# Which engines split the last two weight matrices, and when: an attention block with two feed-forward layers on one core

## The chip, the cores and the metric

The kernel runs on one core of one Trainium2 chip. The metric is the device time of one execution in microseconds (us). The core has five engines that each work through their own instruction list in order and meet through semaphores: TensorE (PE in the profile, PEld for its weight loads), VectorE (DVE), ScalarE (ACT), GpSimd (POOL) and SyncE (SP), which here only starts transfers.

## The reference

Inputs are `q`, `k` and `v` (4 batches, 8 heads, 576 positions, 64 wide) and four weight matrices. What is computed, in short:

```python
out_d = attention over positions averaged by 4 (144 of them), repeated 4 times
out_local = attention with mask |i - j| < 4
x = out_d + out_local, heads side by side             # 2304 tokens x 512
h = x @ w_in;  g = h / (1 + exp(-h));  x = g @ w_out   # 512 -> 2048 -> 512
h = x @ w_in;  g = h if h > 0 else exp(h) - 1;  y = g @ w_out
```

All of it is in float32. Each weight matrix holds 512 x 2048 numbers.

## The kernel before

**Float32 products out of float16 halves.** Every operand of the large matrix products is split into a high half, the value scaled by a power of two and rounded to float16, and a low half, the scaled value minus the high half. A product is three float16 matmuls (high by high, high by low, low by high). So each of the four weights (numbered 0 to 3 in the code, the change's "first" to "fourth") is loaded as float32 into a staging place and turned into halves before it is used. Per weight there are 8 chunks of 128 x 1024 numbers, and five kinds of steps:

- an upper bound of each chunk's row (a maximum by `dve_weight_max` on VectorE or a sum of absolute values by `act_weight_sum` on ScalarE), then `dve_weight_top` over the 8 chunks;
- a turn and a spread across partitions on TensorE (`pe_weight_turn`, `pe_weight_spread`) with `dve_weight_row` and `dve_weight_scale` between and behind them: the power of two;
- `act_weight_scaled`: the chunk times the power of two, in place, on ScalarE (L525);
- `dve_weight_hi`: a float16 copy of it, on VectorE (L532);
- `pool_weight_lo`: scaled chunk minus high half, on GpSimd (L549).

The halves of chunk c are written where chunk c-1 was staged, so the high half of chunk c waits until the low half of chunk c-1 is done (`w_lo`).

**Stages.** A start stage computes attention for the first four head pairs and splits weight 0. Then come eight tiles of 288 tokens of layer one (`tile`, t = 0 to 7). A tile has 32 *places*: in places 0 to 15, the hidden phase, TensorE computes a strip of 128 hidden columns each (`pe_hidden`, L638, 12 matmuls), ScalarE takes a tanh (L648), VectorE gates (`dve_gate1`, L665), ScalarE writes the high half of the gated strip (L655) and VectorE the low half (`dve_low`, L675). In places 16 to 31, the output phase, TensorE computes four output blocks d = 0 to 3 (`pe_out1`, L691, 48 matmuls each), which VectorE scales and stores (`dve_out1`, L702). Blocks and strips alternate between two PSUM banks: block d = 2 waits for `dve_out1` of d = 0, block 3 for that of 1; strip 0 of the next tile waits for `dve_out1` of d = 2 and strip 1 for that of d = 3. The next tile's input is prepared in the output phase too: `dve_x_max` (L587), `pe_x_total` (L545, behind block d = 2 in TensorE's list, in tile 7 behind d = 0), then `dve_split`, ten VectorE steps in a row (L595 to L614), the last of which ends the wait of the next tile's first strip.

Tiles 0 to 5 also carry the attention for the remaining head pairs, a step each two places; tiles 6 and 7 carry none. Weight 1 is split in tile 0, weight 2 in tile 6 and weight 3 in tile 7. Lists of places say at which place of a tile an engine takes a weight step: `SCALED_AT`, `HI_AT`, `LO_AT` (GpSimd, only in tile 0; in tiles 6 and 7 GpSimd has nothing else and just takes its steps as they come) and `MAX_AT`, by which VectorE takes the maxima of weight 2 in tile 5 and those of weight 3 in tile 6. A weight step at a place stands behind that place's other work on its engine. Then follow six tiles of 384 tokens of layer two (L638, L739), which use weights 2 and 3 and carry no weight work.

## Time and profile before

| | us |
|---|---|
| median of 3 runs (lowest, highest) | 965.77 (965.43, 967.0) |
| the profiled execution | 963.48 |
| its span | 961.6 |

The profile is one execution. Its page lists the busy time of each engine, and the trace behind it can be asked for the instructions of an engine in order of time, for groups of like instructions, for waits and for stretches of time. In a row by time, the first number is when it started, the second how long it lasted; like instructions that follow each other are one row with a count, and a bracket at the end gives the idle time of the engine just before and the instruction whose end released it. Matmuls overlap by a modelled tail of 0.16 us, so a TensorE row seems to end that much after the next one starts.

### The profile page before, as it was taken

The page shows a single profiled execution, that of the slowest core. Times are in us where ns is not written, and L with a number is a line of the kernel's source. Part 1 is how long each engine was busy: PE and PEld are TensorE (multiplying, and loading weights), DVE is VectorE, ACT ScalarE, POOL GpSimd, SP SyncE. Part 2 cuts the span into 40 slices and gives each one's busy share as a digit, 9 for nine tenths or more (in the row PEclk, how much of TensorE's full clock was granted, in tenths as well). Part 3 has the DMA queues.
Part 4 walks back from the last instruction along what each step waited for, and adds up shares of the span by engine and source line. Part 5 has one row for each costly group of instructions (what it writes and reads, how often), then busy time and mean ns, then how long its engine had stood idle before and what let it go on. Part 6 is the DMA issues. An engine that isn't in the chain of part 4 may idle for free.

```text
span 961.6 us, 18743 instructions
## 1 busy us (share of the span) xinstructions
PE 907.1 (94%) x6759; PEld 599.5 (62%) x6759; DVE 562.1 (58%) x1255; ACT 417.0 (43%) x1203; POOL 170.4 (18%) x172
## 2 busy tenths in 40 slices
PE   4876789999999999999998979999999999999998
PEld 2554567777777777777776656546455455554553
DVE  4895795847647467476686754617347154373450
ACT  2684761743617436164260614416236063271440
POOL 3356452221212202121042240000000000000000
PEclk8877999999999999999999989999999999999999
DMA  8544201110111101100400000000000000000000
GB/s 262 188 154 151 110 15 51 39 51 13 50 50 37 50 13 50 50 0 0 175 2 1 1 1 1 2 33 1 12 22 0 22 11 11 22 0 22 12 1 33
DMA packets 16269, 41.32 MB, mean 43 GB/s; under 512 B 1792, under 2 KB 1792, under 8 KB 16224
## 3 DMA queue, kind: packets, MB, share of 16 engines
q1 hardware_dynamic: 16224, 40.72, 12.6%
q8 instruction: 28, 0.46, 0.2%
q14 instruction: 17, 0.14, 0.0%
HBM read 36.00 MB, written 4.72 MB: 42 GB/s over the span
## 4 chain that ended last, share of the span: by engine, by line
PE 82%; DVE 10%; ACT 3%; issue 2%; POOL 2%; DMA 1%; SPq 0%; DVEq 0%; ACTq 0%
PE psum L638 35%; PE psum L739 19%; PE psum L691 17%; DVE g_words L675 3%; PE psum L298 2%; PE psum L256 2%; PE psum L274 2%; DMA slots<-in_v_rows 1%; POOL slots L549 1%; PE psum L440 1%; DVE w_max L493 1%; PE psum L244 1%; PE psum L292 1%; DVE slots L532 1%; DVE gs L665 1%
## 5 line engine op out<-in xcount | busy, mean ns | idle before, releaser
L638 PE MATMUL psum<-xs_words,slots 128*128 128x288 f16 (+1 forms) x2688 | 394.7, 305 | 11.8 <-DVE gs L665 7.1
L638 PEld LDWEIGHTS psum<-xs_words,slots 128*128 128x128 f16 x2688 | 259.1, 98 | 130.3 <-DVE gs L665 7.7
L691 PE MATMUL psum<-g_words,slots 128*128 128x288 f16 x1536 | 204.5, 289 | 0.0
L739 PE MATMUL psum<-slots,g_words 128*128 128x512 f16 x864 | 188.1, 379 | 0.0
L691 PEld LDWEIGHTS psum<-g_words,slots 128*128 128x128 f16 x1536 | 148.4, 99 | 40.2
L739 PEld LDWEIGHTS psum<-slots,g_words 128*128 128x128 f16 x864 | 84.6, 98 | 100.1
L378 POOL TENSOR_TENSOR slots<-slots,stat 96x408 f32<-96x408 f32 (+1 forms) x80 | 64.3, 804 | 292.6 <-DVE stat L371 292.6
L648 ACT ACTIVATE act<-psum,x_scl 128x288 f32<-128x288 f32 x64 | 32.0, 500 | 154.7 <-PE psum L638 154.7
L711 ACT ACTIVATE slots<-psum,x_scl 128x384 f32<-128x384 f32 x96 | 55.8, 581 | 87.6 <-PE psum L638 87.6
L675 DVE SCALAR_TENSOR_TENSOR g_words<-gs,g_words 128x288 f16<-128x288 f32 x128 | 86.9, 679 | 0.0
L549 POOL TENSOR_TENSOR slots<-slots 128x1024 f16<-128x1024 f32 x32 | 68.4, 2139 | 95.2 <-DVE slots L532 95.2
L748 ACT ACTIVATE slots<-psum,x_scl 128x512 f32<-128x512 f32 x18 | 12.4, 687 | 165.0 <-PE psum L739 165.0
L720 DVE TENSOR_SCALAR slots<-slots 128x384 f32<-128x384 f32 x96 | 34.6, 360 | 81.0 <-ACT slots L711 81.0
L389 ACT ACTIVATE prob_t<-psum 102x384 f32<-102x384 f32 (+1 forms) x80 | 36.2, 452 | 88.2 <-PE psum L274 54.3
L356 ACT ACTIVATE slots<-g_words,stat 96x102 f32<-96x102 f32 x192 | 70.1, 369 | 8.0 <-DVE stat L339 8.0
L726 DVE SCALAR_TENSOR_TENSOR slots<-slots,x_scl 128x384 f32<-128x384 f32 x96 | 59.3, 618 | 11.7 <-ACT g_words L655 0.5
L655 ACT ACTIVATE g_words<-gs 128x288 f16<-128x288 f32 x128 | 55.7, 435 | 5.8 <-DVE gs L665 5.6
L675 DVE SCALAR_TENSOR_TENSOR g_words<-slots,g_words 128x384 f16<-128x384 f32 x96 | 52.9, 551 | 0.0
L665 DVE SCALAR_TENSOR_TENSOR gs<-xs_words,psum 128x288 f32<-128x288 f32 x64 | 29.0, 454 | 40.6 <-ACT xs_words L648 39.8
L655 ACT ACTIVATE g_words<-slots 128x384 f16<-128x384 f32 x96 | 50.2, 523 | 2.6 <-DVE slots L726 2.6
L595 DVE TENSOR_SCALAR x_scl<-psum 128x1 int32<-128x1 int32 x14 | 2.2, 154 | 83.4 <-PE psum L545 83.4
L712 ACT ACTIVATE slots<-psum 128x384 f32<-128x384 f32 x96 | 46.3, 483 | 0.0
(74 smaller groups left out, 821.8 us busy)
## 6 DMA issues: line engine op xcount, KB each, us to landing
slots<-in_w_in SPq DMA_DIRECT2D x16, 512.0 KB, 9.4
slots<-in_w_out SPq DMA_DIRECT2D x16, 512.0 KB, 7.8
slots<-in_v_win SPq DMA_DIRECT2D x16, 306.0 KB
slots<-in_k_t SPq DMA_DIRECT2D x16, 291.0 KB, 3.1
slots<-in_q_t SPq DMA_DIRECT2D x16, 288.0 KB, 2.8
slots<-in_v_rows SPq DMA_DIRECT2D x32, 144.0 KB
out<-slots SPq DMA_DIRECT2D x18, 256.0 KB, 2.0
```

The costliest lines, as they stand in the source:

```text
L356: last = act.activation(prob[0:QB, s % 2, KW * n:KW * n + KW], s_sb[0:QB, s % 2, n, :], ACT.Exp, bias=stat[0:QB, s % 2, 0, n:n + 1], accum ...
L378: pool.tensor_tensor(own, own, stat[0:rows, s % 2, 3, 0:n].unsqueeze(2).broadcast_to([rows, n, w]), ALU.mult).then_inc(normed, 1)
L549: pool.tensor_tensor(half(i, 1, c), stage(i, c), half(i, 0, c), ALU.subtract).then_inc(w_lo, 1)
L638: mm = pe.matmul(dst, w[:, a, f // FG, c, P * (f % FG):P * (f % FG) + P], xs[:, b, c, :], start=(c == 0 and (a, b) == (0, 0)), stop=(c == ...
L655: act.activation(g[:, 0, f, :], gs[:, f % 2, :], ACT.Copy, scale=HSHIFT / 2 if layer == 0 else 1.0).then_inc(g_hi, 1)
L665: dve.scalar_tensor_tensor(out=gs1[:, f % 2, :], in0=act1[f % 2], scalar=1.0, in1=psum[:, h_bank1[f % 2], 0:TILE1], op0=ALU.add, op1=ALU.m ...
L675: dve.scalar_tensor_tensor(out=g[:, 1, f, :], in0=gs[:, f % 2, :], scalar=HSHIFT / 2 if layer == 0 else 1.0, in1=g[:, 0, f, :], op0=ALU.mu ...
L691: mm = pe.matmul(dst, w_out1_parts[:, a, d, f // (FC // 2), f % (FC // 2), :], g1[:, b, f, :], start=(f == 0 and (a, b) == (0, 0)), stop=( ...
L711: act.activation(act2[:, f % 2, :], src, ACT.Exp, scale=x_col(HINV)).then_inc(acted, 1)
L712: act.activation(rel2[:, f % 2, :], src, ACT.Relu, scale=HSHIFT).then_inc(acted, 1)
L726: dve.scalar_tensor_tensor(out=gs2[:, f % 2, :], in0=own, scalar=x_col(GSCL), in1=rel2[:, f % 2, :], op0=ALU.mult, op1=ALU.add).then_inc(h ...
L739: mm = pe.matmul(dst, g2[:, b, f, P * o:P * o + P], w_out2_parts[:, a, f // FG, f % FG, :], start=(f == 0 and (a, b) == (0, 0)), stop=(f = ...
```

## The change

The steps of weights 2 and 3 change engines and places; those of weight 1 keep their engines and change places.

- Bounds of weights 2 and 3: sums on ScalarE (`act_weight_sum`), no longer maxima on VectorE. Those of weight 2 are taken in tile 5's output phase and those of weight 3 in tile 6's (`SUM_AT`). The sum's full-size output goes to a new buffer `unused`, and each sum waits for the one before it.
- Weights 2 and 3: one ScalarE step `act_weight_hi` scales the staged chunk and writes the float16 high half; one VectorE step `dve_weight_lo` multiplies the staged chunk by the scale and subtracts the high half. Both now stand in the output phases only, of tile 6 for weight 2 and of tile 7 for weight 3 (`HI_AT`, `DVE_LO_AT`). GpSimd has no step of these weights.
- Weight 1 in tile 0: scaled copies, high halves and low halves stand at other places (`SCALED_AT`, `DVE_HI_AT`, `POOL_LO_AT`).
- The first pooling of attention inputs for tile 0 (`dve_pool`) stands before `dve_x_max` at the end of the start stage instead of at tile 0's head. ScalarE's list has tile 5 written out behind its loop.

```diff
@@ -143,6 +143,7 @@
         ones = sb("ones", [P, P])
         ident = sb("ident", [P, P])
         w_top = sb("w_top", [P, 4])
+        unused = sb("unused", [P, CW], F16)
...
@@ -517,8 +518,30 @@
         def act_weight_sum(act, i, c):
 
             act.wait_ge(w_in[i][c], 16)
-            act.activation(g_words[:, CW * (c % 4):CW * (c % 4 + 1)], stage(i, c), ACT.Abs,
+            if c + i > 1:
+                act.wait_ge(w_chunk_max, WCH * i + c)
+            act.activation(unused[:, :], stage(i, c), ACT.Abs,
                            accum_out=w_max[:, i, c:c + 1]).then_inc(w_chunk_max, 1)
+
+        def act_weight_hi(act, i, c):
+            act.wait_ge(w_scale_steps, 3 * i + 3)
+            if i:
+                act.wait_ge(w_lo, WCH * i + c)
+            act.activation(half(i, 0, c), stage(i, c), ACT.Copy,
+                           scale=w_scl[:, i, WSCALE:WSCALE + 1]).then_inc(w_hi, 1)
...
             act.wait_ge(w_scale_steps, 3 * i + 3)
@@ -531,31 +554,23 @@
                 dve.wait_ge(w_lo, WCH * i + c)
             dve.tensor_copy(half(i, 0, c), stage(i, c)).then_inc(w_hi, 1)
...
         def pool_weight_lo(pool, i, c):
             pool.wait_ge(w_hi, WCH * i + c + 1)
             pool.tensor_tensor(half(i, 1, c), stage(i, c), half(i, 0, c), ALU.subtract).then_inc(w_lo, 1)
 
+        def dve_weight_lo(dve, i, c):
+            dve.wait_ge(w_hi, WCH * i + c + 1)
+            dve.scalar_tensor_tensor(out=half(i, 1, c), in0=stage(i, c), scalar=w_scl[:, i, WSCALE:WSCALE + 1],
 
         ROW_AT, SCALE_AT = 1, 3
-        SCALED_AT = {1: [3 + c for c in range(WCH)]}
-        SCALED_AT[2] = SCALED_AT[3] = [5, 8, 11, 14, 16, 17, 18, 19]
-        HI_AT = {1: [4 + 2 * c for c in range(WCH)]}
-        HI_AT[2] = HI_AT[3] = [9 + 2 * c for c in range(WCH)]
-        LO_AT = [5 + 2 * c for c in range(WCH)]
-        MAX_AT = {2: [17, 19, 21, 23, 25, 28, 29, 30], 3: [16, 18, 20, 22, 24, 25, 26, 27]}
+        SUM_AT = {2: [17, 19, 21, 23, 25, 27, 28, 29], 3: [17 + 2 * c for c in range(WCH)]}
+        SCALED_AT = [4, 6, 8, 10, 13, 15, 17, 19]
+        DVE_HI_AT = [5, 7, 9, 11, 14, 16, 18, 20]
+        HI_AT = {2: [16 + 2 * c for c in range(WCH)], 3: [16 + c for c in range(WCH)]}
+        POOL_LO_AT = [6, 8, 10, 12, 15, 17, 19, 21]
+        DVE_LO_AT = {2: [16, 17, 20, 21, 24, 25, 28, 29], 3: [16, 17, 20, 21, 22, 24, 25, 26]}
@@ -564,12 +579,18 @@
                 dve_weight_row(dve, i)
             if place == SCALE_AT:
                 dve_weight_scale(dve, i)
-            if place in HI_AT[i]:
-                dve_weight_hi(dve, i, HI_AT[i].index(place))
-
-        def act_weight_at(act, i, place):
-            if i is not None and place in SCALED_AT[i]:
-                act_weight_scaled(act, i, SCALED_AT[i].index(place))
+            if i == 1 and place in DVE_HI_AT:
+                dve_weight_hi(dve, 1, DVE_HI_AT.index(place))
+            if i > 1 and place in DVE_LO_AT[i]:
+                dve_weight_lo(dve, i, DVE_LO_AT[i].index(place))
+
+        def act_weight_at(act, i, next_i, place):
+            if i == 1 and place in SCALED_AT:
+                act_weight_scaled(act, 1, SCALED_AT.index(place))
+            if i in HI_AT and place in HI_AT[i]:
+                act_weight_hi(act, i, HI_AT[i].index(place))
+            if next_i is not None and place in SUM_AT[next_i]:
+                act_weight_sum(act, next_i, SUM_AT[next_i].index(place))
@@ -895,13 +916,14 @@
                     dve_weight_scale(dve, 0)
                 if k in HI_SLOTS:
                     dve_weight_hi(dve, 0, HI_SLOTS.index(k))
+            dve_pool(dve, 4, 0, False)
             dve.wait_ge(o_used, START)
             dve_x_max(dve, 0, 0, 0)
             dve_split(dve, 0, 0, 0)
             dve_weight_top(dve, 1)
 
             def tile(t, attention, weight=None, next_weight=None, last=False):
-                if attention:
+                if attention and weight is None:
                     dve_pool(dve, 2 * t + 4, 0, False)
                 for f in range(FC):
                     dve_gate1(dve, t, f)
@@ -916,8 +938,6 @@
                         for k, half_slot in slots_in(attention, place):
                             slot_dve(dve, 2 * t + 4, k, SEG, half_slot)
                         dve_weight_at(dve, weight, place)
-                        if next_weight is not None and place in MAX_AT[next_weight]:
...
-            def tile(t, attention, weight=None):
...
             tile(0, True, 1)
-            with act.Fori(1, ATT_TILES) as t:
+            with act.Fori(1, ATT_TILES - 1) as t:
                 tile(t, True)
-            tile(ATT_TILES, False, 2)
+            tile(ATT_TILES - 1, True, None, 2)
+            tile(ATT_TILES, False, 2, 3)
...
@@ -1033,18 +1054,14 @@
 
                     if weight is not None and place < 2 * (WCH - len(LO_SLOTS)) and place % 2 == 0:
                         pool_weight_lo(pool, 0, len(LO_SLOTS) + place // 2)
-                    if weight is not None and place in LO_AT:
-                        pool_weight_lo(pool, weight, LO_AT.index(place))
+                    if weight is not None and place in POOL_LO_AT:
+                        pool_weight_lo(pool, weight, POOL_LO_AT.index(place))
                     for k, half in slots_in(True, place):
                         slot_pool(pool, 2 * t + 4, k, SEG, half)
 
             segment(0, 1)
             with pool.Fori(1, ATT_TILES) as t:
                 segment(t)
-            for c in range(WCH):
-                pool_weight_lo(pool, 2, c)
-            for c in range(WCH):
-                pool_weight_lo(pool, 3, c)
```

Three TensorE helper functions are moved in the file with their text unchanged.

## Rows read from the trace of the kernel before

**Rows 1.** the page, part 1: busy time of each engine

```profile
PE 907.1 (94%) x6759; PEld 599.5 (62%) x6759; DVE 562.1 (58%) x1255; ACT 417.0 (43%) x1203; POOL 170.4 (18%) x172
```

**Rows 2.** TensorE by time, tiles 6 and 7: start, us, what, idle before

```profile
467.95 1.63 PE L638 MATMUL psum<-xs_words,slots 128*128 128x288 f16 x12
...
473.95 15.01 PE L638 MATMUL psum<-xs_words,slots 128*128 128x288 f16 x120
...
489.93 3.11 PE L638 MATMUL psum<-xs_words,slots 128*128 128x288 f16 x24 [0.97 <-DVE gs L665]
...
495.49 17.80 PE L691 MATMUL psum<-g_words,slots 128*128 128x288 f16 x144
...
517.57 0.59 PE L545 MATMUL psum<-x_scl,ones 128*128 128x1 f32 x2 [4.27 <-DVE x_scl L587]
...
525.21 1.63 PE L638 MATMUL psum<-xs_words,slots 128*128 128x288 f16 x12
...
551.84 6.04 PE L691 MATMUL psum<-g_words,slots 128*128 128x288 f16 x48
...
563.36 0.59 PE L545 MATMUL psum<-x_scl,ones 128*128 128x1 f32 x2 [5.47 <-DVE x_scl L587]
...
583.74 6.50 PE L638 MATMUL psum<-xs_words,slots 128*128 128x384 f16 x39
```

**Rows 3.** VectorE, then GpSimd, by time, hidden phase of tile 6

```profile
487.04 2.24 DVE L675 SCALAR_TENSOR_TENSOR g_words<-gs,g_words 128x288 f16<-128x288 f32 x1
...
486.84 2.13 POOL L549 TENSOR_TENSOR slots<-slots 128x1024 f16<-128x1024 f32 x1 [34.20 <-DVE slots L532]
```

**Rows 4.** VectorE by time, output phases of tiles 6 and 7

```profile
511.67 4.59 DVE L493 TENSOR_REDUCE w_max<-slots 128x1 f32<-128x1024 f32 x4
...
516.17 1.34 DVE L587 TENSOR_REDUCE x_scl<-x_all 128x1 f32<-128x1152 f32 x1
...
520.98 1.12 DVE L614 SCALAR_TENSOR_TENSOR xs_words<-x_all,x_scl,xs_words 128x864 f16<-128x864 f32 x1
...
561.56 1.74 DVE L587 TENSOR_REDUCE x_scl<-x_all 128x1 f32<-128x1536 f32 x1
...
567.22 1.42 DVE L614 SCALAR_TENSOR_TENSOR xs_words<-x_all,x_scl,xs_words 128x1152 f16<-128x1152 f32 x1
```

**Rows 5.** stretches: us, busy time of each engine, granted clock, DMA share, GB/s

```profile
438.88:467.95 29.07, 29.07 (x272) 22.71 (x271) 20.81 (x45) 7.07 (x30) 3.25 (x4) 1.00 0.26 97
...
517.57:525.21 7.64, 7.64 (x51) 5.74 (x51) 4.14 (x11) 0.00 (x0) 0.00 (x0) 0.79 0.01 2
```

**Rows 6.** groups by line and shape: xcount, busy, mean ns, idle before

```profile
L614 DVE SCALAR_TENSOR_TENSOR xs_words<-x_all,x_scl,xs_words 128x864 f16<-128x864 f32 x4 | 4.5, 1119 | 0.1
...
L614 DVE SCALAR_TENSOR_TENSOR xs_words<-x_all,x_scl,xs_words 128x1152 f16<-128x1152 f32 x2 | 2.8, 1418 | 0.1
...
L525 ACT ACTIVATE slots<-slots,w_scl 128x1024 f32<-128x1024 f32 x32 | 35.8, 1138 | 3.2 <-DVE w_scl L515 3.2
...
L520 ACT ACTIVATE g_words<-slots 128x1024 f32<-128x1024 f32 x8 | 8.4, 1046 | 0.0
...
L648 ACT ACTIVATE act<-psum,x_scl 128x288 f32<-128x288 f32 x64 | 32.0, 500 | 154.7 <-PE psum L638 154.7
...
L665 DVE SCALAR_TENSOR_TENSOR gs<-act,psum 128x288 f32<-128x288 f32 x64 | 28.8, 450 | 16.8 <-ACT act L648 16.7
...
L309 DVE TENSOR_REDUCE slots<-slots 128x144 f32<-128x576 f32 x16 | 11.9, 744 | 4.0 <-DMA slots<-in_k_t 3.4 <-issue 0.6
```

**Rows 7.** VectorE, then TensorE, by time, end of the start stage

```profile
82.02 1.35 DVE L587 TENSOR_REDUCE x_scl<-x_all 128x1 f32<-128x1152 f32 x1
...
84.71 0.28 PE L545 MATMUL psum<-x_scl,ones 128*128 128x1 f32 x2
```

**Rows 8.** ScalarE by time in tile 0, then one row of waits, 90 to 165 us

```profile
102.19 1.15 ACT L525 ACTIVATE slots<-slots,w_scl 128x1024 f32<-128x1024 f32 x1 [1.84 <-DVE w_scl L515]
...
PE psum L638 <- DVE gs L665: 3.2, 5, 1.0
```

More of the change, by code:

```diff
@@ L519, in act_weight_sum @@
             act.wait_ge(w_in[i][c], 16)
-            act.activation(g_words[:, CW * (c % 4):CW * (c % 4 + 1)], stage(i, c), ACT.Abs,
+            if c + i > 1:
+                act.wait_ge(w_chunk_max, WCH * i + c)
+            act.activation(unused[:, :], stage(i, c), ACT.Abs,
                            accum_out=w_max[:, i, c:c + 1]).then_inc(w_chunk_max, 1)
-        def act_weight_scaled(act, i, c):
+        def act_weight_hi(act, i, c):
             act.wait_ge(w_scale_steps, 3 * i + 3)
-            act.activation(stage(i, c), stage(i, c), ACT.Copy,
-                           scale=w_scl[:, i, WSCALE:WSCALE + 1]).then_inc(w_scaled, 1)
-        def dve_weight_hi(dve, i, c):
-            dve.wait_ge(w_scaled, WCH * i + c + 1)
             if i:
-                dve.wait_ge(w_lo, WCH * i + c)
-            dve.tensor_copy(half(i, 0, c), stage(i, c)).then_inc(w_hi, 1)
+                act.wait_ge(w_lo, WCH * i + c)
+            act.activation(half(i, 0, c), stage(i, c), ACT.Copy,
+                           scale=w_scl[:, i, WSCALE:WSCALE + 1]).then_inc(w_hi, 1)
         def pe_weight_turn(pe, i):
@@ L545, in pe_x_total, with act_weight_scaled, dve_weight_hi @@
             pe.matmul(total, ones[:, :], x_col(XMAX), start=True, stop=True).then_inc(x_all_max, 1)
+        def act_weight_scaled(act, i, c):
+            act.wait_ge(w_scale_steps, 3 * i + 3)
+            act.activation(stage(i, c), stage(i, c), ACT.Copy,
+                           scale=w_scl[:, i, WSCALE:WSCALE + 1]).then_inc(w_scaled, 1)
+        def dve_weight_hi(dve, i, c):
+            dve.wait_ge(w_scaled, WCH * i + c + 1)
+            if i:
+                dve.wait_ge(w_lo, WCH * i + c)
+            dve.tensor_copy(half(i, 0, c), stage(i, c)).then_inc(w_hi, 1)
         def pool_weight_lo(pool, i, c):
@@ L549, in pool_weight_lo @@
             pool.tensor_tensor(half(i, 1, c), stage(i, c), half(i, 0, c), ALU.subtract).then_inc(w_lo, 1)
+        def dve_weight_lo(dve, i, c):
+            dve.wait_ge(w_hi, WCH * i + c + 1)
+            dve.scalar_tensor_tensor(out=half(i, 1, c), in0=stage(i, c), scalar=w_scl[:, i, WSCALE:WSCALE + 1],
+                                     in1=half(i, 0, c), op0=ALU.mult, op1=ALU.subtract).then_inc(w_lo, 1)
         ROW_AT, SCALE_AT = 1, 3
[L553 to L558 removed]
+        SUM_AT = {2: [17, 19, 21, 23, 25, 27, 28, 29], 3: [17 + 2 * c for c in range(WCH)]}
[4 more added lines that the diff above has]
+        DVE_LO_AT = {2: [16, 17, 20, 21, 24, 25, 28, 29], 3: [16, 17, 20, 21, 22, 24, 25, 26]}
         def dve_weight_at(dve, i, place):
@@ L918, in tile @@
                         dve_weight_at(dve, weight, place)
-                        if next_weight is not None and place in MAX_AT[next_weight]:
-                            dve_weight_max(dve, next_weight, MAX_AT[next_weight].index(place))
                     splits = d == (0 if last else 2)
@@ L967, in _, with tile @@
                     act_weight_sum(act, 1, SUM_SLOTS.index(k))
-            def tile(t, attention, weight=None):
+            def tile(t, attention, weight=None, next_weight=None):
                 for f in range(FC):
@@ L975, in tile @@
                         slot_act(act, 2 * t + 4, k, SEG, half)
-                    act_weight_at(act, weight, f)
+                    act_weight_at(act, weight, next_weight, f)
                 act_high(act, 0, t, FC - 1)
@@ L980, in tile @@
                         slot_act(act, 2 * t + 4, k, SEG, half)
-                    act_weight_at(act, weight, place)
+                    act_weight_at(act, weight, next_weight, place)
             tile(0, True, 1)
-            with act.Fori(1, ATT_TILES) as t:
+            with act.Fori(1, ATT_TILES - 1) as t:
                 tile(t, True)
-            tile(ATT_TILES, False, 2)
+            tile(ATT_TILES - 1, True, None, 2)
+            tile(ATT_TILES, False, 2, 3)
             tile(NT1 - 1, False, 3)
```

## Prediction

> **What bounds the kernel now.** I read the busy shares first: TensorE is busy for 907 of 961.6 us [rows 1], so a change pays only where TensorE stands still or runs slowly. Next I read TensorE in order of time for tiles 6 and 7, where weights 2 and 3 are split [rows 2]. The reader should look at the brackets. A hidden phase runs at full pace for ten strips (120 matmuls in 15.01 us, 1.5 us a strip) while ScalarE already scales two chunks beside it; so without VectorE's and GpSimd's steps it is TensorE's own pace. Then it stops for 0.97 us on the gate, and again four strips' work later; tile 7 repeats the pair, so four such stops. The output phase runs 144 matmuls in 17.80 us, then stops 4.27 us in tile 6; in tile 7 it stops 5.47 us already after the first block. Both stops end with the maximum of the next tile's input (L587).
>
> Two causes are seen on the other engines. While GpSimd makes a low half for 2.13 us, VectorE's `dve_low` beside it takes 2.24 us [rows 3]; it began 0.20 us after GpSimd and ended 0.31 after it, and its gates queue behind it. In the output phase four maxima of weight 3 (4.59 us) stand in VectorE's list ahead of L587 [rows 4]; in tile 7 it is the high halves, each waiting for GpSimd, that stand there. A long stop also costs clock: in the 7.64 us after tile 6's stop the granted clock averages 0.79 of full speed [rows 5], between the levels of 2.4 and 1.2 GHz, and 48 matmuls need 7.64 less the exchange's 0.4, 7.2 us, instead of a third of 17.64 (17.80 less the tail), 5.88.
>
> So tile 6 lasts 525.21 - 467.95 = 57.3 us and tile 7 583.74 - 525.21 = 58.5 us [rows 2].
>
> **Part 1, hidden phases of tiles 6 and 7.** High and low halves leave them, GpSimd has no step there, and ScalarE's scaled copies go as well. The four stops go. Each costs 0.97 plus the modelled tail of 0.16. Tile 7's hidden phase lasted 551.84 - 525.21 = 26.6 us [rows 2]; without its pair it is 24.4, the turn and spread of the bound still in it. I take 24.4 for both tiles.
>
> **Part 2, one round of high and low half.** Now ScalarE writes the high half and VectorE the low half, and the next high half waits for this low half: a chain that crosses engines twice a chunk. The high half is shaped as the scaled copy, with a narrower output: 1.14 us [rows 6]. The low half is the two-input form of `dve_split`: 1119 ns at 864 columns and 1418 at 1152, so 1.04 ns a column and 1.28 us at 1024 [rows 6]. Two crossings cost about 0.1 together (the maximum ends at 517.51, TensorE answers at 517.57 [rows 4, 2]). A round is 2.5 us. The trace has no crossing chain of just these two engines; the ends I keep are 2.3 (each step 0.1 shorter) and 3.0.
>
> The Trainium skill ("VectorE: DVE Perf Modes", the section on the TRN2 errata) gives a float32 two-input step (columns + 151) / 0.96 ns, an estimate of 1.22 us at 1024. At 1152 columns it would give 1.36 where the row has 1.42, so the row's figure stands. By the page the sum below would be some 0.9 us better.
>
> **Part 3, output phase of tile 6.** Times count from its first matmul. The last strip's tanh (0.50), gate (0.45) and high half (about the same) come first [rows 6], with the hand-overs 1.6 us (an estimate from these). Six rounds stand ahead of L587: 1.6 + 15.0 = 16.6; L587 takes 1.34 [rows 4], so TensorE gets its answer at 18.0. It finishes block 2 at 17.64, so the stop shrinks from 4.27 to 0.4. The exchange of the maximum on TensorE (0.59 less the tail [rows 2]) brings 18.4, block 3 ends at 24.3. From the exchange's start to the end of `dve_split` was 520.98 + 1.12 - 517.57 = 4.53 us [rows 4, 2]: 22.5. Then come the last two low halves, which VectorE's list puts behind it: 23.8, and a round later 26.3; `dve_out1` of block 3 stands behind them: 26.8. TensorE needs its bank for strip 1 of tile 7 at 25.9: a new stop of 1.0. ScalarE's sums of weight 3 (1.05 each and a short read [rows 6]) fit into ScalarE's half of each round, so they cost nothing while a round is over 2.3.
> Tile 6 becomes 24.4 + 24.3 = 48.7, **8.6 less**.
>
> **Part 4, tile 7.** Hidden: 24.4 + 1.0 = 25.4, **1.2 less**. Output: 1.6 and two rounds, 6.6; L587 there 1.74 [rows 4], 8.4. Block 0 is done at 5.9: a stop of 2.5 instead of 5.47. TensorE goes on at 8.8 and could end at 26.5. `dve_split` ends 5.28 after the exchange (567.22 + 1.42 - 563.36 [rows 4, 2]): 13.7. One low half whose high half is ready, 15.0, two rounds, 20.0: `dve_out1` of block 1 is done at 20.5 and block 3 starts at 20.6 anyway. Three more rounds: 27.5, and 28.0 with `dve_out1` of block 2, for which layer two's first strip waits. A fall of the clock after the 2.5 us stop would add up to 1.3 (what it cost in tile 6) to TensorE's 26.5 and stays hidden behind this 28.0. Before, 583.74 - 551.84 = 31.9: **3.9 less**. Parts 3 and 4 give 13.7.
>
> **Part 5, sums of weight 2 in tile 5.** VectorE loses eight maxima there; ScalarE gets eight sums, 8 x 1.2 us with the read, and is busy for only 7.07 of the phase's 29.07 us [rows 5]. Four lie between attention steps and four behind the last. Their cost is nothing while an exponential never comes due during a sum; if every one of the first four is late by a sum, 4.8 us. The wait of each sum for the one before finds it done, in the start stage as well.
>
> **Part 6, start stage and tile 0.** `dve_pool` is two reductions of 0.74 (the row of L309 stands for both [rows 6]), at most 1.5 us ahead of L587, which ended at 83.37 and TensorE asked at 84.71 [rows 7]: its cover is the warming matmuls ahead of the exchange, and 0 to 0.1 us is left (1.5 if they were gone). The moved steps of weight 1 can only act on the 3.2 us, in five waits, that TensorE stood on gates in tile 0 [rows 8], 4.0 with the tails. One of these is seen to go: the first scaled copy stood ahead of a tanh and held ScalarE for 1.84 us for the scale [rows 8]; it now stands a place later, behind attention's exponentials. High halves now follow attention's VectorE steps and low halves follow attention's GpSimd step instead of leading it. Against it: as many low halves still run against `dve_low`. Bounds: 1.5 us worse (one more low half in the output phase, each can hold VectorE for some 1.8) and 4.0 better. I take 2.5, nearer the upper end, since the scaled copy's stop is the one that certainly goes and the later ones stem from the same order.
>
> **Sum.** 13.7 + 2.5 = 16.2. Against the profiled execution's own 963.48 (1.9 of it outside the span): 947.3. The median lies 2.3 above that execution: **949.6**.
>
> **Rivals.** (a) *Tile 0 gives nothing*: then 952.1. The Trainium skill ("SBUF — State Buffer", Who interferes with whom) says that a VectorE step with two SBUF inputs and a GpSimd step that reads SBUF exclude each other for a whole instruction, whichever starts first. By that rule the eight low halves of weight 1 cost the same blocked time wherever they stand; the 2.24 against 2.13 us of rows 3 agrees. The order, not the blocked time, is what I count on. Chance 0.2.
> (b) *Rounds of 3.0 us.* What for: the two engines have not been seen in such a chain. Against: ScalarE's steps of this size keep 1.14 throughout [rows 6]. Seven rounds lie on the path of each tile: 14 x 0.5 = 7 worse, 956.6. Chance 0.1.
> (c) *Attention held by the sums* of part 5: 949.6 + 4.8 = 954.4. Chance 0.04.
> (d) *Slower than before*: the crossing chain becomes the bound of both output phases. It decides from 16.2 / 14 = 1.16 us more per round, at 3.7 us; at 4.0 it would be 970.6. A step stretched as `dve_low` is beside GpSimd would do it; but GpSimd has no work there, which is why I give it 0.05.
> (e) *Better*: 2.3 us a round gives 2.8 more, and all 4.0 of tile 0 gives 1.5 more: 945.3. Chance 0.11.
> (f) *The hidden phases don't speed up* because something else holds them: 4.5 us are lost, 954.1. The ten strips at full pace speak against it. Chance 0.02.
> My forecast has 0.48.
>
> **Range and chances.** From 945.0, just below (e), to 956.0: this leaves out (d) and most of (b), under 0.2. Anything within 0.2% (about 1.9 us, what a measurement of this kernel can tell from no change) needs a round between 3.5 and 3.8 us: 0.02, taken from (d). Faster 0.95, same 0.02, slower 0.03.
>
> **What would show it.** Right: no bracket on L638 with the gate in tiles 6 and 7; no `dve_low` (L675) over 1 us there; high and low half alternating at 2.5 us; stops of about 0.4 (tile 6) and 2.5 us (tile 7) ahead of L545 and one of 1.0 at tile 7's second strip; layer two's first strip about 16 us earlier; 16 GpSimd low halves instead of 32; tile 0 ending 2.5 us earlier. Wrong: rounds over 3 us, or a stop in tile 5 that ends on an exponential.

## The result and the profile after

The changed kernel takes **952.35 us** (median of 4 runs, 950.88 to 953.12) beside 965.83 for the kernel before in the same set: 13.5 us less, a ratio of 0.986 (95% interval 0.984 to 0.987). The forecast was 949.6, the range 945.0 to 956.0.

Its profiled run took 952.83 us, with a span of 951.0. The table cuts both spans at the start of the first strip of each tile, as rows 2 do for tiles 6 and 7.

| us | before | after |
|---|---|---|
| up to the first strip of tile 0 | 88.96 | 93.04 |
| tile 0 | 74.86 | 74.30 |
| tiles 1 to 5 | 304.13 | 304.07 |
| tile 6 | 57.26 | 48.47 |
| tile 7 | 58.53 | 53.21 |
| layer two to the end | 377.88 | 377.88 |

So tiles 6 and 7 gave 14.1 us, and in this pair of executions 3.5 us were lost ahead of tile 1. On the page, TensorE is as busy as in [rows 1]; VectorE and GpSimd have less to do and ScalarE more:

```profile
PE 906.7 (95%) x6759; PEld 600.4 (63%) x6759; DVE 547.2 (58%) x1239; ACT 435.9 (46%) x1235; POOL 136.5 (14%) x156
```

TensorE of the changed kernel by time, tiles 6 and 7 (start, us, what; in brackets the idle time before), to be laid beside [rows 2]:

```profile
476.50 19.27 PE L659 MATMUL psum<-xs_words,slots 128*128 128x288 f16 x156
495.61 17.80 PE L712 MATMUL psum<-g_words,slots 128*128 128x288 f16 x144
513.76 0.38 PE L544 MATMUL psum<-x_scl,ones 128*128 128x1 f32 x2 [0.35 <-DVE x_scl L608]
...
522.40 0.27 PE L535 MATMUL psum<-ident,w_max 128*1 128x128 f32 x1 [0.89 <-DVE w_max L499]
...
526.03 19.27 PE L659 MATMUL psum<-xs_words,slots 128*128 128x288 f16 x156
...
553.44 0.38 PE L544 MATMUL psum<-x_scl,ones 128*128 128x1 f32 x2 [2.26 <-DVE x_scl L608]
553.68 17.80 PE L712 MATMUL psum<-g_words,slots 128*128 128x288 f16 x144
573.09 2.11 PE L659 MATMUL psum<-xs_words,slots 128*128 128x384 f16 x12 [1.61 <-DVE x_all L723]
```

The hidden phases run 156 of their 192 matmuls in one piece, with no stop on the gate. The stops of 4.27 and 5.47 us have become 0.35 and 2.26, and two more, 0.89 and 1.61, stand at the beginnings of tile 7 and of layer two. The 0.89 ends with `dve_weight_top` (L499), which VectorE runs right behind the `dve_out1` of block 3.

A round by time, ScalarE and then VectorE (same columns), in tile 6:

```profile
499.73 1.15 ACT L530 ACTIVATE slots<-slots,w_scl 128x1024 f16<-128x1024 f32 x1 [0.37 <-DVE slots L563]
500.78 1.04 ACT L523 ACTIVATE unused<-slots 128x1024 f16<-128x1024 f32 x1
501.73 0.19 ACT L523 ACTIVATION_READ_ACCUMULATOR unused<-slots 128x1 f32 x1
502.29 1.15 ACT L530 ACTIVATE slots<-slots,w_scl 128x1024 f16<-128x1024 f32 x1 [0.37 <-DVE slots L563]
...
500.91 1.28 DVE L563 SCALAR_TENSOR_TENSOR slots<-slots,w_scl 128x1024 f16<-128x1024 f32 x1 [1.28 <-ACT slots L530]
```

A round is 502.29 - 499.73 = 2.56 us: the high half 1.15, the low half 1.28, and hand-overs. ScalarE's sum lies wholly inside it, with 0.37 us to spare; VectorE sits idle for half of each round. By the groups, the sizes hold for all sixteen chunks (busy, mean ns, idle before):

```profile
L563 DVE SCALAR_TENSOR_TENSOR slots<-slots,w_scl 128x1024 f16<-128x1024 f32 x16 | 20.5, 1284 | 14.9 <-ACT slots L530 14.9
L530 ACT ACTIVATE slots<-slots,w_scl 128x1024 f16<-128x1024 f32 x16 | 18.3, 1146 | 22.2 <-DVE slots L563 22.2
```

Tile 0 gained almost nothing, 0.56 us in this pair. VectorE and GpSimd by time there:

```profile
112.12 2.64 DVE L696 SCALAR_TENSOR_TENSOR g_words<-gs,g_words 128x288 f16<-128x288 f32 x1
...
111.31 1.05 POOL L379 TENSOR_TENSOR slots<-slots,stat 72x288 f32<-72x288 f32 x1 [4.31 <-DVE stat L372]
112.32 2.12 POOL L559 TENSOR_TENSOR slots<-slots 128x1024 f16<-128x1024 f32 x1
```

The row of TensorE's waits that stood in [rows 8] (us in total, times, longest) now reads as the first row here; the second is the only other stop of more than 0.3 us in the tile behind its first strip:

```profile
PE psum L659 <- DVE gs L686: 5.9, 6, 2.3
PE psum L293 <- DVE x_all L414: 0.6, 1, 0.6
```

GpSimd's low half (L559) now starts right behind the attention step's normalisation (L379), and VectorE's `dve_low` (L696, 0.45 us when alone) takes 2.64 us beside it. TensorE stands 5.9 us on gates instead of 3.2. Yet the tile is no longer than before, because TensorE's stops on attention's steps have shrunk. In the kernel before, tile 0 had these besides the row of [rows 8], and tiles 1 to 5 have no such stop:

```profile
PE psum L292 <- DVE slots L400: 2.1, 1, 2.1
PE psum L292 <- DVE x_all L413: 1.2, 1, 1.2
PE psum L298 <- DVE x_all L413: 1.1, 2, 0.8
```

They add up to 4.4 us, and now 0.6 is left. Most of them had the same cause as the stops on gates. Here is the longest, VectorE and then TensorE by time; GpSimd's low half L549 ran from 112.62 to 114.74 us, and VectorE came to attention's L400 late:

```profile
112.35 2.71 DVE L675 SCALAR_TENSOR_TENSOR g_words<-gs,g_words 128x288 f16<-128x288 f32 x1
...
116.73 0.47 PE L292 MATMUL psum<-prob_t,slots 72*64 72x72 f32 x8 [2.07 <-DVE slots L400]
```

Three `dve_low` in tile 0 took over 2 us before, and an attention stop follows each of them; five take over 2 us now.

The end of the start stage, TensorE and VectorE by time:

```profile
84.78 2.25 PE L441 MATMUL psum<-ident 128*128 128x256 f16 x19
87.98 0.35 PE L544 MATMUL psum<-x_scl,ones 128*128 128x1 f32 x2 [0.95 <-DVE x_scl L608]
93.04 0.90 PE L659 MATMUL psum<-xs_words,slots 128*128 128x288 f16 x3 [3.81 <-DVE xs_words L635]
...
90.00 2.98 DVE L635 SCALAR_TENSOR_TENSOR xs_words<-x_all,x_scl,xs_words 128x288 f16<-128x288 f32 x1
```

The stretch of the warming matmuls (L441, matmuls of a constant whose result nobody uses), with the granted clock third from the end (columns as in [rows 5]):

```profile
84.70:87.10 2.40, 2.33 (x23) 1.77 (x19) 2.20 (x4) 1.73 (x4) 2.40 (x2) 1.00 0.01 3
```

The warming matmuls, which were to cover the two pooled sums, took 2.25 us at the full granted clock (1.00). In the kernel before they took 3.36, and this is the row of that stretch there:

```profile
81.50:84.90 3.40, 3.40 (x24) 2.63 (x23) 1.71 (x2) 1.19 (x4) 3.40 (x4) 0.66 0.00 0
```

### The profile page after: what moved, and what is told of

It reads as the page before. It is cut to its first block, busy times and chain, and to the rows that moved or that the text cites. A ratio compares the mean times of both kernels' runs of the same rounds, so it can differ in the third digit from the quotient of the medians.

```text
span 951.0 us, 18738 instructions
## 1 busy us (share of the span) xinstructions
PE 906.7 (95%) x6759; PEld 600.4 (63%) x6759; DVE 547.2 (58%) x1239; ACT 435.9 (46%) x1235; POOL 136.5 (14%) x156
## 3 DMA queue, kind: packets, MB, share of 16 engines
q1 hardware_dynamic: 16224, 40.72, 12.8%
## 4 chain that ended last, share of the span: by engine, by line
PE 83%; DVE 9%; ACT 3%; issue 2%; DMA 2%; POOL 0%; SPq 0%; DVEq 0%; ACTq 0%
PE psum L659 38%; PE psum L760 20%; PE psum L712 15%; PE psum L299 2%; PE psum L257 2%; DVE slots L563 2%; DVE g_words L696 2%; ACT slots L530 2%; PE psum L275 2%; DMA slots<-in_v_rows 2%; PE psum L441 1%; PE psum L293 1%; PE psum L245 1%; DVE slots L555 1%; DVE xs_words L635 1%
## 5 line engine op out<-in xcount | busy, mean ns | idle before, releaser
L659 PE MATMUL psum<-xs_words,slots 128*128 128x288 f16 (+1 forms) x2688 | 394.6, 305 | 12.8 <-DVE gs L686 5.9
L712 PE MATMUL psum<-g_words,slots 128*128 128x288 f16 x1536 | 200.8, 286 | 0.0
L379 POOL TENSOR_TENSOR slots<-slots,stat 96x408 f32<-96x408 f32 (+1 forms) x80 | 65.0, 813 | 300.3 <-DVE stat L372 300.3
L696 DVE SCALAR_TENSOR_TENSOR g_words<-gs,g_words 128x288 f16<-128x288 f32 x128 | 77.7, 607 | 0.0
L696 DVE SCALAR_TENSOR_TENSOR g_words<-slots,g_words 128x384 f16<-128x384 f32 x96 | 53.0, 552 | 0.0
L616 DVE TENSOR_SCALAR x_scl<-psum 128x1 int32<-128x1 int32 x14 | 2.1, 153 | 82.2 <-PE psum L544 82.1
L335 DVE SCALAR_TENSOR_TENSOR g_words<-psum,slots 96x408 f32<-96x408 f32 x48 | 27.5, 573 | 26.2 <-PE psum L257 25.0
```

The lines of the kernel that those rows point to most:

```text
L379: pool.tensor_tensor(own, own, stat[0:rows, s % 2, 3, 0:n].unsqueeze(2).broadcast_to([rows, n, w]), ALU.mult).then_inc(normed, 1)
L659: mm = pe.matmul(dst, w[:, a, f // FG, c, P * (f % FG):P * (f % FG) + P], xs[:, b, c, :], start=(c == 0 and (a, b) == (0, 0)), stop=(c == ...
L696: dve.scalar_tensor_tensor(out=g[:, 1, f, :], in0=gs[:, f % 2, :], scalar=HSHIFT / 2 if layer == 0 else 1.0, in1=g[:, 0, f, :], op0=ALU.mu ...
L712: mm = pe.matmul(dst, w_out1_parts[:, a, d, f // (FC // 2), f % (FC // 2), :], g1[:, b, f, :], start=(f == 0 and (a, b) == (0, 0)), stop=( ...
```

## The experiments

The theory: the rounds of two engines, a high half on ScalarE and then its low half on VectorE, explain tiles 6 and 7; tile 0 is held by GpSimd's low half against VectorE's steps; and the pooled sums cost time where the warming matmuls are short. The rivals are named with each run. Ratios are to the kernel before in the same set of runs; of the changed kernel there were two sets, 0.9857 (952.35 us) and 0.9861 (950.9).

### The size of a round

**high_half_twice** writes each high half of the third and fourth weights a second time before the low half may start.

```diff
             act.activation(half(i, 0, c), stage(i, c), ACT.Copy,
+                           scale=w_scl[:, i, WSCALE:WSCALE + 1]).then_inc(w_hi_first, 1)
+            act.wait_ge(w_hi_first, WCH * (i - 2) + c + 1)
+            act.activation(half(i, 0, c), stage(i, c), ACT.Copy,
                            scale=w_scl[:, i, WSCALE:WSCALE + 1]).then_inc(w_hi, 1)
```

> The changed kernel, but ScalarE writes each high half of weights 2 and 3 twice, the second write behind a wait for the first, so that each round of high and low half grows by about 1.2 us (2.56 to 3.8). Theory A (the crossing chain bounds both output phases, seven rounds on the path of each tile): 14 x 1.2 = 17 us slower than the changed kernel, 969, and so a little slower than before (965.8), as the prediction's break-even of 3.7 us a round says. Rival B (TensorE's own work still covers part of the rounds): under 961.

Measured: 969.45 us, 1.0045 (1.0029 to 1.0061) of the kernel before. ScalarE, then TensorE, by time:

```profile
504.19 1.15 ACT L531 ACTIVATE slots<-slots,w_scl 128x1024 f16<-128x1024 f32 x1 [0.37 <-DVE slots L567]
...
507.93 1.15 ACT L531 ACTIVATE slots<-slots,w_scl 128x1024 f16<-128x1024 f32 x1 [0.38 <-DVE slots L567]
...
520.38 0.58 PE L548 MATMUL psum<-x_scl,ones 128*128 128x1 f32 x2 [7.43 <-DVE x_scl L612]
520.83 8.92 PE L716 MATMUL psum<-g_words,slots 128*128 128x288 f16 x48
...
590.20 2.08 PE L663 MATMUL psum<-xs_words,slots 128*128 128x384 f16 x6 [5.26 <-DVE x_all L727]
```

A round is 507.93 - 504.19 = 3.74 us, 1.18 more. The stop in tile 6 grows from 0.35 to 7.43, which is six rounds of 1.18, and the block behind it runs 48 matmuls in 8.92 us instead of 6.04, as after the long stops before the change. Tile 7's output phase grows from 27.96 to 36.42, seven rounds; its stop of 0.89 is gone. Tiles 6 and 7 together take 119.25 us instead of 101.68. Theory A said 969 us. The rounds are the bound of both phases, and just past the 3.7 us that rival (d) put down as its point the kernel is slower than before.

**stage_offset_1p5** stages both weights one and a half chunks behind their final place instead of one, so that the next high half no longer lands on the chunk whose low half is being made. Places stay. Beside the lines shown, each low half waits for the one before it, and the sums' unread output goes to space that is free at the time.

```diff
-        STAGE = [2 * WCH + 1, WCH + 1, 2 * WCH + 1, 3 * WCH + 1]
+        STAGE = [2 * WCH + 1, WCH + 1, 2 * WCH + 1.5, 3 * WCH + 1.5]
...
-                act.wait_ge(w_lo, WCH * i + c)
+                act.wait_ge(w_lo, WCH * i + (c if i == 1 else max(c - 1, 0)))
```

> The third and fourth weights are staged one and a half chunks behind their final places instead of one, so that a high half no longer overwrites the chunk whose low half is still being made: ACT's next high half runs beside VectorE's low half. Places and work stay the same (the sums' scratch moves to words that are free then). Theory A (the rounds of 2.56 us, ACT's 1.15 and VectorE's 1.28 one behind the other, make the four stops that are left in tiles 6 and 7, 0.35 + 0.89 + 2.26 + 1.61 = 5.1 us): a round takes 1.3 to 1.4 us in tile 7 and 2.4 (high half and sum on ACT) in tile 6; the stops of 0.35, 0.89 and 1.61 go, that of 2.26 falls to about 1.1; tiles 6 and 7 take 97.6 to 98.2 us instead of 101.7, and the time is 3.5 to 4.1 us below the changed kernel. Theory B (the stops come from the order of VectorE's work alone, or ACT and VectorE hold each other up when they run side by side): L563 or L530 grows, tiles 6 and 7 stay within 1 us of 101.7.

Measured: 947.09 us, 0.982 (0.9804 to 0.9836), 3.8 us below the changed kernel beside it (after_again). Tiles 6 and 7 take 97.20 us. VectorE, ScalarE and TensorE by time in tile 7:

```profile
544.61 2.61 DVE L569 SCALAR_TENSOR_TENSOR slots<-slots,w_scl 128x1024 f16<-128x1024 f32 x2 [0.66 <-ACT slots L535]
553.93 3.92 DVE L569 SCALAR_TENSOR_TENSOR slots<-slots,w_scl 128x1024 f16<-128x1024 f32 x3
...
543.37 2.17 ACT L535 ACTIVATE slots<-slots,w_scl 128x1024 f16<-128x1024 f32 x2
...
548.94 0.38 PE L549 MATMUL psum<-x_scl,ones 128*128 128x1 f32 x2 [1.10 <-DVE x_scl L614]
```

Low halves now follow each other at 1.31 us, and of the four stops only the one of 2.26 leaves more than 0.2 us, 1.10. Neither engine slows the other down: over both weights a low half still takes 1.28 us on average and a high half 1.14. The crossing was the cost, not the work.

### The maxima

**maxima_on_vector** gives the maxima of both weights back to VectorE, at the places they had before the change.

```diff
-            if next_i is not None and place in SUM_AT[next_i]:
-                act_weight_sum(act, next_i, SUM_AT[next_i].index(place))
...
+                        if next_weight is not None and place in MAX_AT[next_weight]:
+                            dve_weight_max(dve, next_weight, MAX_AT[next_weight].index(place))
```

> The changed kernel with the bounds of weights 2 and 3 as maxima on VectorE again, at the places of the kernel before; high and low halves as changed. Theory A (VectorE idles 1.28 us in each round and a maximum of 1.2 fits in; only the two maxima that share no round stand ahead of the next tile's maximum, and the last three of weight 2 hold up tile 6's start by 0.9): 3.3 us slower than the changed kernel, 955.6. Rival B (the maxima alone made the 4.27 us stop of tile 6 and bring it back whole, beside the 0.9): 957.5 or more. Rival C (the sums on ScalarE are worth nothing): 952.4.

Measured: 956.12 us, 0.9905 (0.988 to 0.9929). VectorE, then TensorE, by time in tile 6:

```profile
510.03 3.46 DVE L494 TENSOR_REDUCE w_max<-slots 128x1 f32<-128x1024 f32 x3
...
514.81 0.59 PE L544 MATMUL psum<-x_scl,ones 128*128 128x1 f32 x2 [4.10 <-DVE x_scl L608]
515.26 8.40 PE L712 MATMUL psum<-g_words,slots 128*128 128x288 f16 x48
```

The first five maxima (1.21 us each) fit into VectorE's idle half of the rounds. The last three stand ahead of L608, and the stop of 4.10 us and the slower block behind it are back: tile 6 takes 55.68 us instead of 48.47. Of these 7.2 us, 6.3 lie in the output phase and 0.9 at the tile's beginning, which waits for the maxima of the third weight in tile 5; tile 7 takes 1.0 less. The time lies between theory A (955.6) and rival B (957.5), with the stop itself back almost whole, as B said. So what the sums on ScalarE are worth (4.6 us by the ratios, 6.2 by tiles 6 and 7 of the traces) hangs for the most part on three maxima and their place.

### Tile 0 and the second weight

**w1_places_before** puts the second weight's steps in tile 0 back to their old places; all else is as changed.

```diff
-        SCALED_AT = [4, 6, 8, 10, 13, 15, 17, 19]
-        DVE_HI_AT = [5, 7, 9, 11, 14, 16, 18, 20]
+        SCALED_AT = [3 + c for c in range(WCH)]
+        DVE_HI_AT = [4 + 2 * c for c in range(WCH)]
...
-        POOL_LO_AT = [6, 8, 10, 12, 15, 17, 19, 21]
+        POOL_LO_AT = [5 + 2 * c for c in range(WCH)]
```

> The changed kernel with weight 1's steps of tile 0 at the places of the kernel before; everything else as changed. Theory A (the places are worth what the traces show, a tile 0 of 72.1 instead of 72.7 us): 952.9, 0.5 slower than the changed kernel. Rival B (the places do bring the forecast 2.5 us and something else in the changed tile 0 took them): 954.8 and a tile 0 of 74 to 75 us. Rival C (GpSimd's low halves block the same time wherever they stand): no difference.

Measured: 951.82 us, 0.9865 (0.9845 to 0.9886), not to be told from the changed kernel by the time, as rival C said. In the trace tile 0 takes 76.00 us (73.8 as the expectation counts, from the tile's second row of matmuls on, above theory A's 72.7 and below B's 74 to 75), where five executions with the new places and the same start stage (the changed kernel twice, and the three experiments above) show 73.8 to 75.05. So by the traces the new places are worth 0.9 to 2.2 us, not 2.5, and one execution stands for the old ones. TensorE stands 3.9 us on gates there and 5.1 on attention's steps. Part of the spread is clock: behind the stop of 2.27 us on a gate, the next strip's twelve matmuls took 3.06 us in the profile of the changed kernel, at a granted clock of 0.50, and 1.64 in that of after_again, at 1.00.

**w1_on_two_engines** makes the second weight in tile 0 as the others: ScalarE writes the high half, VectorE the low half, and L559 leaves the tile.

```diff
-                dve_weight_hi(dve, 1, DVE_HI_AT.index(place))
+                dve_weight_lo(dve, 1, DVE_HI_AT.index(place))
...
-                act_weight_scaled(act, 1, SCALED_AT.index(place))
+                act_weight_hi(act, 1, SCALED_AT.index(place))
...
-                    if weight is not None and place in POOL_LO_AT:
-                        pool_weight_lo(pool, weight, POOL_LO_AT.index(place))
```

> The second weight, in tile 0, is made as the third and fourth are: ACT writes the f16 high half straight from the staged chunk, VectorE makes the low half, GpSimd's L559 is gone from the tile. Theory A (what holds tile 0 is GpSimd's low half, which keeps VectorE's g-low L696 at 2.12 to 2.85 us instead of 0.45, five times, while TensorE stands 5.9 us on the gate): those stops go; VectorE's step grows from 0.75 to 1.28 us, five of them beside the strips, which gives some 1 to 2 us back; tile 0 goes from 74.3 to 69.5 to 72 us, and the time is 2 to 5 us below the changed kernel. Theory B (what holds tile 0 is VectorE's own load): 8 x 0.53 = 4.2 us more work for VectorE there, tile 0 75 to 78 us, the time 1 to 4 us above the changed kernel.

Measured: 947.25 us, 0.9812 (0.9793 to 0.983), 3.7 us below after_again; tile 0 takes 71.16 us, its output phase 29.00 as in a tile without a weight. VectorE's `dve_low` in tile 0 (shortest, median and longest in ns), then TensorE's wait on gates:

```profile
L696 DVE SCALAR_TENSOR_TENSOR g_words<-gs,g_words x16: 444/452/883, 100.4 to 136.3; 128x288 f16<-128x288 f32 x16
```

```profile
PE psum L659 <- DVE gs L686: 3.0, 4, 1.8
```

No `dve_low` is over 0.88 us, though VectorE has more work than before. It was GpSimd's low half beside it, not VectorE's load. The longest stop that is left, 1.8 us, stands behind a low half of the weight that takes 1.97 us instead of 1.28, VectorE first and GpSimd's attention step beside it second:

```profile
116.62 1.97 DVE L563 SCALAR_TENSOR_TENSOR slots<-slots,w_scl 128x1024 f16<-128x1024 f32 x1
...
116.64 0.86 POOL L379 TENSOR_TENSOR slots<-slots,stat 96x408 f32<-96x408 f32 x1 [1.78 <-DVE stat L372]
```

### The pooled sums

**pool_at_tile_head** and **pool_head_again** are one kernel in two sets of runs: the first pooled sums go back to the head of tile 0.

```diff
-            dve_pool(dve, 4, 0, False)
             dve.wait_ge(o_used, START)
...
-                if attention and weight is None:
+                if attention:
```

> The changed kernel (952.35 us) with one part undone: dve_pool stands again at tile 0's head instead of ahead of the maximum at the end of the start stage. Theory A (the move costs: the warming matmuls that were to cover it took 2.25 us in the changed kernel's trace where they took 3.36 before, and TensorE then stood 0.95 us for the maximum): about 1.0 us faster than the changed kernel, 951.3, with no idle time ahead of the first L544. Rival B (the move is free, as the prediction had it, and the later start of tile 0, 95.21 against 91.14 us, is spread between executions): 952.3, no difference.

> The changed kernel with the first pooled sums back at the head of tile 0, once more, beside pool_sums_twice. Theory A: no wait at L544, and from the start of the last group of warming matmuls to the second strip about 10.6 us, against some 12.9 with one pair ahead of the exchange and 14.4 with two. Theory B: the same stretch with either, within 0.5 us.

Measured: 949.69 us, 0.9837 (0.9814 to 0.9859), and 948.96 us, 0.9841 (0.9828 to 0.9855). **pool_sums_twice**, in the second of these sets, does the sums ahead of the exchange twice (one of the two added steps is shown).

```diff
+            dve.tensor_reduce(g_words[:, 0:SP], q_sb[:, 0, :].rearrange("p (n f) -> p n f", f=FACTOR), AX.X, ALU.add)
...
             dve_pool(dve, 4, 0, False)
```

> The changed kernel, in which the two pooled sums ahead of the exchange at the end of the start stage (L310, L312, 0.74 us each) are done twice, the first pair into words that nobody reads. Theory A (nothing covers them: TensorE waits 0.95 us for L608 already with one pair, and every further one stands in front of L608): the wait at L544 grows from 0.95 to about 2.4 us and the time to 1.5 us above the changed kernel, 3 to 4 us above pool_head_again. Theory B (they are covered, and the start stage only spreads): a wait of 1 us or less and the time within 1 us of pool_head_again.

Measured: 950.15 us, 0.9851 (0.9838 to 0.9865). TensorE and VectorE by time in pool_sums_twice:

```profile
85.72 0.35 PE L544 MATMUL psum<-x_scl,ones 128*128 128x1 f32 x2 [2.27 <-DVE x_scl L608]
...
86.93 1.35 DVE L633 TENSOR_SCALAR xs_words<-x_all,x_scl 128x288 f16<-128x288 f32 x1
88.31 0.52 DVE L635 SCALAR_TENSOR_TENSOR xs_words<-x_all,x_scl,xs_words 128x288 f16<-128x288 f32 x1
```

and in pool_head_again:

```profile
83.62 0.28 PE L544 MATMUL psum<-x_scl,ones 128*128 128x1 f32 x2
...
87.06 2.52 DVE L635 SCALAR_TENSOR_TENSOR xs_words<-x_all,x_scl,xs_words 128x864 f16<-128x864 f32 x1
```

The wait came as theory A said: none, 0.95 and 2.27 us with no pair, one and two. The time did not: two pairs cost 1.2 us over none, not 3 to 4, and by the ratios nothing over one. The traces show a part of what gives it back. GpSimd works off four low halves of 2.1 us around that point, and the pooled sums shift which of VectorE's steps meets one: in the profile of the changed kernel L635 takes 2.98 us, with two pairs 0.52. From the first of the last warming matmuls to the second strip it is 10.5 us in pool_head_again, 12.8 to 12.9 with one pair and 12.2 with two, where 10.6, 12.9 and 14.4 were expected. To the end of tile 0 it is 80.4 to 81.2 us without a pair (three executions), 82.1 to 83.4 with one (five) and 81.7 with two (one). So in the traces the move costs about 2 us, by the wait and by the meeting with GpSimd together; the two can't be added up from the waits alone, and the clock granted in tile 0 spreads these stretches as well.

### All together

**after_again** is the changed kernel beside the next three; **offset_and_order** takes the offset, puts the maximum of tile 7 ahead of all low halves and the third weight's high halves ahead of the sums, and the pooled sums back to the tile's head; **three_together** adds the second weight on two engines; **three_pool_in_start** is the same with the pooled sums where the change had them.

```diff
-        HI_AT = {2: [16 + 2 * c for c in range(WCH)], 3: [16 + c for c in range(WCH)]}
+        HI_AT = {2: [16 + c for c in range(WCH)], 3: [16 + c for c in range(WCH)]}
...
-        SUM_AT = {2: [17, 19, 21, 23, 25, 27, 28, 29], 3: [17 + 2 * c for c in range(WCH)]}
+        SUM_AT = {2: [17, 19, 21, 23, 25, 27, 28, 29], 3: [24 + c for c in range(WCH)]}
...
-        DVE_LO_AT = {2: [16, 17, 20, 21, 24, 25, 28, 29], 3: [16, 17, 20, 21, 22, 24, 25, 26]}
+        DVE_LO_AT = {2: [16, 17, 18, 20, 21, 22, 24, 25], 3: [20, 21, 22, 24, 25, 26, 28, 29]}
```

> The changed kernel once more, beside the three that follow, to be compared with them in one set of runs. Both theories: 0.984 to 0.987 of the kernel before; tiles 6 and 7 take 101.7 us together, tile 0 74 to 75 us, and the move of the first pooled sums (L310, L312) shows as a wait of TensorE of about 0.95 us at L544 ahead of the first tile, or as none where the stage runs at another clock.

> The offset of one and a half chunks, and with it: the third weight's high halves ahead of the sums on ACT in tile 6, VectorE's low halves in the first three strips of the output phase there, the maximum ahead of all low halves in tile 7, and the first pooled sums back at the head of tile 0. Theory A: all four stops in tiles 6 and 7 go (5.1 us, tiles 6 and 7 at 96.6 to 97 us), and the move back gives the 1.9 us that it gave alone, so that the time is 6 to 7 us below the changed kernel, about 945 us. Theory B: new stops take their place, on VectorE's output step L723 above all, and less than 4 us is left.

> Offset of one and a half chunks, new order in tiles 6 and 7 and the first pooled sums at the head of tile 0, as in offset_and_order, and with them the second weight on ACT and VectorE in tile 0, as in w1_on_two_engines. Theory A (the two gains lie in different tiles and add up): tile 0 at 71 to 73 us with an output phase of 29.0, tiles 6 and 7 at 95.7 as in offset_and_order, the time 2.5 to 4 us below 942.7, that is 938.5 to 940.5 us, or 0.972 to 0.974 of the kernel before. Theory B (with the pooled sums at the tile's head, VectorE's longer step holds the first strips): tile 0 stays above 74 us and the time within 1 us of 942.7.

> As three_together, but the first pooled sums (L310, L312) stay where the change put them, ahead of the exchange at the end of the start stage. Theory A (the sums stand in the way of the activations' maximum L608 for which TensorE waits, which nothing gives back later): 0.9 to 2 us above three_together, with a wait of some 0.95 us at L544 wherever the warming matmuls run at full clock. Theory B (what pool_at_tile_head gained was the spread of the start stage): within 0.5 us of three_together.

| kernel | us | ratio (95%) | tile 0 | tiles 6 and 7 |
|---|---|---|---|---|
| after_again | 950.9 | 0.9861 (0.984 to 0.9883) | 73.76 | 101.67 |
| offset_and_order | 942.69 | 0.9764 (0.9747 to 0.978) | 75.53 | 95.72 |
| three_together | 940.8 | 0.9746 (0.9724 to 0.9768) | 72.52 | 95.71 |
| three_pool_in_start | 940.93 | 0.9748 (0.9725 to 0.977) | 71.17 | 95.71 |

In offset_and_order TensorE goes through tile 7 from block 0 to block 1 without a stop:

```profile
540.10 6.04 PE L718 MATMUL psum<-g_words,slots 128*128 128x288 f16 x48
546.12 17.80 PE L718 MATMUL psum<-g_words,slots 128*128 128x288 f16 x144
```

Its 8.2 us under after_again are 5.95 in tiles 6 and 7 and, in the traces, 1.7 between the warming matmuls and the end of tile 0; 6 to 7 in all were expected. three_together gained 3.05 more there by the trace, 1.7 by the ratios, which is inside the intervals but under what was expected. The last pair speaks against a cost of the pooled sums: the traces differ by 2.2 us in that stretch (77.35 and 79.55), the medians by 0.1. With the two earlier comparisons at about 2 us, the cost by the time is between 0 and 2 us and stays open.

## Why the prediction held, and where it didn't

**The sign and the size** came from the right place. Tiles 6 and 7 gave 14.1 us where Parts 3 and 4 said 13.7: tile 6 took 48.47 us (48.7), tile 7's hidden phase 25.25 (25.4), its output phase 27.96 (28.0). The stops were 0.35, 0.89, 2.26 and 1.61; Parts 3 and 4 named the first three as 0.4, 1.0 and 2.5, and had the fourth as layer two's wait for `dve_out1`. The second ends with the step right behind the `dve_out1` that Part 3 named.

**Part 1** held: the ten strips at full pace did stand for all sixteen. Rival (f) is out.

**Part 2** held: 2.56 us against 2.5. The low half took 1.28 us, as worked out from the rows of 864 and 1152 columns. The Trainium skill's "VectorE: DVE Perf Modes" (the section on the TRN2 errata) states its formula for a float32 `tensor_tensor`; for 1024 columns that gives an estimate of 1.22. The step here has a scalar besides its two tensors, and this trace sides with the row. Rivals (b) and (d) are out, but (d) had its point right: the round of 3.74 us made the kernel slower than before.

**Part 5** held: tile 5's output phase takes 29.00 us, with the sums in it, after 29.07. Rival (c) is out.

**Part 6, tile 0**, is one of the two steps that failed. The term was 2.5 us; the places gave 0.9 to 2.2, by the traces with w1_places_before. Two sentences of it are wrong. One is that the moved steps can only act on the 3.2 us of [rows 8]: another 4.4 us of TensorE's stops stood on attention's steps, 4.0 of them behind a `dve_low` that GpSimd's low half had held. The other is that the later stops stem from the same order as the first. The tanh's stop did go, but a GpSimd low half that follows attention's normalisation instead of leading it meets the `dve_low` of the same place, and the stops moved: 5.9 us on gates and 0.6 on attention, where it had been 3.2 and 4.4. In mechanism rival (a) was the nearer one: beyond the 0.45 us that it takes alone, `dve_low` lost 9.7 us in tile 0 before and 11.2 after. The Trainium skill ("SBUF — State Buffer", Who interferes with whom) says that a VectorE step with two SBUF inputs and a GpSimd step that reads SBUF exclude each other for a whole instruction; 2.64 us of L696 beside 2.12 of L559 agree. That (a)'s 952.1 us is almost the measured 952.35 is luck: in the traces the places did give something, and the pooled sums took it back. Only taking the low half off GpSimd got more (w1_on_two_engines, 3.7 us).

**Part 6, the pooled sums**, is the other. They were costed at 0 to 0.1 us, because TensorE asked only 1.34 us after the maximum had ended [rows 7]. That slack belonged to an execution in which the warming matmuls took 3.36 us at a granted clock of 0.66. At 1.00 they take 2.25, and 0.95 us of wait comes out; with the shift against GpSimd the traces show about 2 us, the times 0 to 2. The prediction kept 1.5 for the case that the cover is gone, but didn't ask how long the cover is at the other clock.

**The sum** in the traces: 14.1 less in tiles 6 and 7, and 0.7 more (mean of five executions, -0.2 to 1.1) from the warming matmuls to the end of tile 0, where 2.5 less was expected. That makes 13.4, and the medians differ by 13.5; that the two agree so closely is in part luck, since a single execution stands for the kernel before, with its warming matmuls at 0.66. The 2.7 us that are missing from the 16.2 are Part 6's 3.2 (the 2.5 that didn't come and the 0.7 that were lost), less the 0.4 that tiles 6 and 7 gave on top.

**The reference execution** hid one thing more. The warming matmuls begin at 81.51 us in the profile before and at 84.78 in that after, and between 80.3 and 84.8 in the fourteen executions of this study, and the clock granted between 34 and 52 us was 1.00 before and 0.61 after. So the two spans, 10.6 us apart, show 2.9 less than the medians. By these executions a difference of two single spans of this kernel is good to about 4 us, and one of tile 6 or 7 to 0.2.

## What to carry to other kernels

When a chain crosses two engines for every chunk, ask first whether its wait is one for data or one for space: half a chunk more of distance between the staged and the final copy made two steps of 1.15 and 1.28 us run side by side, and was worth 3.8 us here. When a step is said to be hidden, write down how long its cover is at each of TensorE's two clock levels, and take the shorter. A GpSimd step over SBUF that runs beside VectorE's two-input steps can hold one of them for its whole length. Here moving its place mostly chose the victim (gates instead of attention, 0.9 to 2.2 us by the traces), and moving the work to another engine gave 3.7 us. And when a step is moved, count every stop that it may have caused on the bounding engine, not only those of one kind.

## What the hardware showed unasked

In the row of tile 0 above, L696 began 0.20 us ahead of L559, while L379 was still running, and ended 0.32 us after L559: a VectorE step can miss its turn between two GpSimd steps that follow each other without a gap, and then it waits for the long one although it came first. The row of 2.71 us from the kernel before shows the same: it began 0.27 us ahead of L549, while another GpSimd step was running, and ended 0.32 after it. And the same two reductions, put ahead of the same exchange, cost about 2 us in the traces the first time and no more the second; that the shift moved VectorE's next steps past GpSimd's is a part of it (L635 2.98 and 0.52 us), and the rest was not traced.
